# Strided values, a copy, code alignment and the order of loads in the first half of a fused attention kernel

**Profiler page.** One profiled execution on the slowest core, in us unless ns is written; L12 is line 12 of the kernel. 1 busy time (PEld: TensorE's weight loads), 2 busy tenths in 40 slices (PEclk: granted clock), 3 DMA queues, 4 the chain that ended last, 5 costly groups with the idle time before them and its releaser, 6 DMA issues.

```text
span 514.6 us, 15233 instructions
## 1 busy us (share of the span) xinstructions
PE 506.7 (98%) x6109; PEld 467.8 (91%) x6109; DVE 374.1 (73%) x895; ACT 313.7 (61%) x834; POOL 136.5 (27%) x170
## 2 busy tenths in 40 slices
PE   8899999999999999999999999999999999999997
PEld 6577999999999999999999999898998899889985
DVE  4769986775766667657575499699689918986990
ACT  3479379098197296295493484378378527855752
POOL 8029984262022361022372251600000000000000
PEclk9899999999999999999999999999999999999999
DMA  9983334354243253242213604122204020410003
GB/s 200 241 247 55 68 85 69 62 161 64 52 101 73 86 122 60 77 68 60 79 48 109 265 5 160 70 103 105 83 2 161 15 89 1 160 71 14 1 1 102
DMA packets 102171, 46.24 MB, mean 90 GB/s; under 512 B 91476, under 2 KB 91604, under 8 KB 102100
## 3 DMA queue, kind: packets, MB, share of 16 engines
q1 hardware_dynamic: 97150, 37.62, 28.4%
q0 software_dynamic: 2208, 6.98, 3.8%
q10 hardware_dynamic: 2742, 0.66, 0.8%
HBM read 32.26 MB, written 12.98 MB: 88 GB/s over the span
## 4 chain that ended last, share of the span: by engine, by line
PE 82%; DVE 10%; ACT 4%; issue 3%; DVEq 0%
PE ps L911 20%; PE ps L757 7%; PE ps L758 7%; PE ps L759 7%; PE ps L854 6%; PE ps L856 6%; PE ps L857 6%; PE ps L808 5%; PE ps L809 5%; PE ps L810 5%; PE ps L620 2%; PE ps L682 2%; ACT sm L946 2%; PE ps L743 1%; PE ps L663 1%
## 5 line engine op out<-in xcount | busy, mean ns | idle before, releaser
L550 POOL TENSOR_TENSOR k_lo<-k,k_hi 128x288 fp32r<-128x288 f32 x64 | 59.5, 938 | 118.7 <-ACT k_hi L969 118.7
L808 PE MATMUL ps<-k_hi,wb_hi 128*128 128x288 f32 x256 | 76.1, 297 | 0.0
L809 PE MATMUL ps<-k_lo,wb_hi 128*128 128x288 f32 x256 | 75.5, 295 | 0.0
L810 PE MATMUL ps<-k_hi,wb_lo 128*128 128x288 f32 x256 | 75.4, 295 | 0.0
L854 PE MATMUL ps<-x_hi,wi_hi 128*128 128x288 f32 x224 | 66.1, 295 | 1.1 <-DVE x2s L1325 1.0
L757 PE MATMUL ps<-xk_hi,wa_hi 128*128 128x288 f32 x224 | 67.0, 299 | 0.0
L856 PE MATMUL ps<-x_lo,wi_hi 128*128 128x288 f32 x224 | 66.3, 296 | 0.0
L758 PE MATMUL ps<-xk_lo,wa_hi 128*128 128x288 f32 x224 | 66.1, 295 | 0.0
L759 PE MATMUL ps<-xk_hi,wa_lo 128*128 128x288 f32 x224 | 66.0, 295 | 0.0
L911 PE MATMUL ps<-wb_hi,g_hi 128*128 128x512 f32 x144 | 56.9, 395 | 0.0
L911 PE MATMUL ps<-wb_lo,g_hi 128*128 128x512 f32 x144 | 56.9, 395 | 0.0
(11 more groups left out here) (130 smaller groups left out, 1265.7 us busy)
## 6 DMA issues: line engine op xcount, KB each, us to landing
x_raw<-x2d SPq DMA_DIRECT2D x12, 576.0 KB, 5.6
x2d<-xt POOLq DMA_DIRECT2D x8, 576.0 KB, 3.8
out_dram<-ob SPq DMA_DIRECT2D x16, 256.0 KB, 2.1
raw<-in_q_dram SPq DMA_DIRECT2D x96, 36.0 KB, 1.9
raw<-in_k_dram SPq DMA_DIRECT2D x96, 36.0 KB, 1.9
x2d<-x2s SPq DMA_DIRECT2D x4, 576.0 KB, 3.7
wk_raw<-in_moe_w_k_dram SPq DMA_DIRECT2D x4, 512.0 KB, 7.7
wv_raw<-in_moe_w_v_dram SPq DMA_DIRECT2D x4, 512.0 KB, 6.2
```

What stands on the lines that cost most here:

```text
L550: nc.gpsimd.tensor_tensor(k2_lo[:, m], k2[:, m % K2RING], k2_hi[:, m].bitcast(F32), ALU.subtract).then_inc(k2_done, 1)
L808: nc.tensor.matmul(dst, wb_hi[:, f, cols], k2_hi[:, f, :], start=(f == 0), stop=False)
L809: nc.tensor.matmul(dst, wb_hi[:, f, cols], k2_lo[:, f, :], start=False, stop=False)
L810: mm = nc.tensor.matmul(dst, wb_lo[:, f, cols], k2_hi[:, f, :], start=False, stop=(f == FT - 1))
```

**Starting point.**

| what | us |
|---|---|
| median of 3 runs (range) | 516.87 (516.04 to 517.5) |
| the profiled execution's own time | 516.37 |
| its span in the trace | 514.6 |
| TensorE matmul busy in the span | 506.7 (98%) |
| VectorE, ScalarE busy | 374.1, 313.7 |
| granted TensorE clock, share of full speed, 8 to 16 us | 1.00 |
| the same, 16 to 18 and 18 to 20 us | 0.58, 0.57 |
| the same, 20 to 40 us | 1.00 |

**Computes.**

```python
scores = scale * np.matmul(q, k.transpose(0, 1, 3, 2))          # q, k, v: (4, 8, 576, 64)
mask_local = (rel >= 0) & (rel < 32)                            # heads 0-3
mask_strided = (rel >= 0) & (pos[None, :] % 32 == pos[:, None] % 32)   # heads 4-7
attn = softmax(np.where(masks, scores, -1e9))
x = heads_side_by_side(attn @ v)                                # (4, 576, 512)
x_prev = shifted_by_one_position(x)
xk = mu_k * x + (1 - mu_k) * x_prev
xr = mu_r * x + (1 - mu_r) * x_prev
x2 = sigmoid(xr @ w_r) * (np.maximum(xk @ w_k, 0) ** 2 @ w_v)   # w_k: 512 x 1024
h = np.maximum(x2 @ w_in, 0)
out = (h * sigmoid(conv3(h, conv_w))) @ w_out
```

**Change tried.** In half 0 the six loads of the last head's strided v go ahead of the w_k loads; the last two of the four w_k loads wait for `const_turned`. TensorE's program is aligned (`addr_align(256)`) ahead of the constants' transpose; the filling matmuls between are 12 and 6 instead of 6 and 4; `values(0, 2)` comes ahead of the first w_k products. The copy of the second local block is ScalarE's, behind `exps(0, 2)`, and VectorE runs `normalize(0, 2)` in its place, ahead of `mix_k(0, 0)`.

```diff
--- before.py
+++ after.py
@@ -76,6 +76,7 @@
     K2RING = 4
     LOW_COLS = 256
     WARM_START, WARM_COLS, WARM_SLOT = 26, 224, 4
+    FETCH = 256
 
     REST = S % P
     NT = (S // P, S // P + 1)
@@ -427,10 +428,13 @@
             load_rows(sp, 0, 0, True)
             load_v_local(sp, 0, 0)
 
+            load_v_strided(sp, 0, 0, range(HG - 1, HG), vs_head)
             for i in range(WK_IN):
+                if i == WK_IN // 2:
+
+                    sp.wait_ge(const_turned, 1)
                 src, raw_w, _, _ = weights1[i]
                 sp.dma_start(raw_w, src).then_inc(w1_loaded[i], 16)
-            load_v_strided(sp, 0, 0, range(HG - 1, HG), vs_head)
             for strided in (False, True):
                 for T in range(2):
                     load_rows(sp, 1, T, strided)
@@ -825,17 +829,17 @@
             turn_runs(True)
             keep_warm(WARM_SLOT)
             scores(0, 2)
+            pe.addr_align(FETCH)
             pe.wait_ge(const_loaded, 16 * 3)
             nc.tensor.transpose(ps[:, BC, CC:CC + CR], rows_c[:, :], ident[0:CR, 0:CR]).then_inc(const_turned, 1)
-            keep_warm(WARM_SLOT + WARM_SLOT // 2)
+            keep_warm(3 * WARM_SLOT)
             values(0, 0)
             values(0, 1)
-            keep_warm(WARM_SLOT)
-            for m in range(EARLY_M):
-                plain_w_k(m, (0,))
+            keep_warm(WARM_SLOT + WARM_SLOT // 2)
             values(0, 2)
-            for m in range(EARLY_M):
-                plain_w_k(m, range(1, EARLY_T))
+            for t in range(EARLY_T):
+                for m in range(EARLY_M):
+                    plain_w_k(m, (t,))
 
             for h in range(NH):
                 for slot in range(SLOTS):
@@ -1023,6 +1027,10 @@
             act.wait_ge(const_turned, 1)
             nc.scalar.copy(cols_c[:, :], ps[:, BC, CC:CC + CR]).then_inc(const_copied, 1)
             exps(0, 2)
+
+            act.wait_ge(o_done, 2)
+            nc.scalar.copy(xT[:, 0:PAIRS, 1 + Q * SET_L:1 + HALF],
+                           ps[:, BS:BS + PAIRS, 0:Q * (TILES_L - SET_L)]).then_inc(o_copied, 1)
 
             act.wait_ge(o_done, block_at(1))
             for pair, which in ((0, 1), (1, 0), (1, 1)):
@@ -1380,10 +1388,9 @@
             normalize(0, 0)
             normalize(0, 1)
             copy_out(0, 0)
-            copy_out(0, 1)
+            normalize(0, 2)
             dve.wait_ge(const_copied, 1)
             mix_k(0, 0)
-            normalize(0, 2)
             mix_k(0, 1)
 
             dve.wait_ge(o_done, block_at(1))
```

**Predicted.** TensorE, busy 506.7 of 514.6 us, was taken as the bound. Its stream would be ahead by about 20.37 - 19.15 = 1.2 us, some lost to transfers or clock, leaving 1.1 us: 515.8 us, range 514.7 to 518.0.

**After the run.** About level: a run takes 0.46% more time than it did.

The changed kernel takes 519.48 us (median of 22 runs, 516.92 to 522.19) against 516.88 us (22 runs, 515.54 to 519.53) of the kernel before: the ratio is 1.0046, with a 95% interval of 1.0034 to 1.0058. It is slower by about 2.4 us. The profiled execution took 520.8 us, with a span of 519.0 us against 514.6; it is 1.3 us above its kernel's median, so the 4.4 us between the two traces are more than the change costs in the median.

What follows compares the result with a forecast made beforehand.

Steps and rivals of the forecast that it cites:

- TensorE bounds the kernel and the gain is how much sooner its stream begins: Whole kernel: TensorE busy 506.7 of 514.6 us, hardly pausing from the first w_k product at 20.37 us; an earlier start gains.
- the stop of 2.18 us in the filling matmuls: At 13.18 us, no semaphore named: read as TensorE waiting for its own instructions behind the w_k transfers; not all gain.
- the alignment puts the boundary ahead of the constants' transpose: Start of the kernel: the aligned boundary of TensorE's instructions was to lie ahead of that transpose; no size given.
- ScalarE and VectorE would have the strided values ready near 19.15 us: Before the products: exponentials finished at 17.53 us, normalization taking 1.57 us, so the strided block's values can start near 19.15 us.
- the values then run through and the first product starts near 20.3 us: Strided values take about 1.02 us while VectorE mixes x for 1.16 us; first product near 20.3 us, values already done.
- the issue of half of w_k behind the constants' transpose: Start of the kernel: putting half of w_k there should let TensorE's instructions arrive sooner; no separate size given.
- a late transfer or the clock would take only some of the gain: At the stream's start: of about 1.2 us lead these may take some, leaving 1.1 us expected.
- The strongest way to the other side: Stop ahead of transpose, late constants, low clock, twelve slow filling matmuls: stream about 2 us later, 518.9 us; slower chance 0.14.

**Why the prediction was wrong.**

**The main cause.** The change brings TensorE's strided values forward to 19.23 us, but its own program did not come with them: in the profiled run it stood for 2.82 us, from 19.61 to 22.44, for the next packet of its code. Nothing else was awaited there, and the granted clock then went from 1.00 to 0.71 and 0.50, the lower of its two levels (1.2 instead of 2.4 GHz), just as the w_k products began. The changed kernel with the last two w_k loads held back until 17 us instead of 13.4 has the same program without the stop and shows what it cost: it came to the second half's rows at 25.20 us, the changed kernel at 29.80, the kernel before at 26.73. Of the 4.60 us between the first two, 3.24 lie before the first w_k product (20.25 against 23.49 us), nearly all of it the stop, and 1.36 behind it, where the 20 records of the first products took 6.47 us instead of 5.12. That is shown for the profiled runs. It does not follow that the change would pay without the stop: this kernel's median is 519.9 us, as the same edit holds back all later loads and other waits take its place, and all five variants that kept the strided values ahead took 518.58 to 520.9 us, each with a wait for something else or a shorter one for code.

**That TensorE bounds the kernel and the gain is how much sooner its stream begins: right for the change, but only half of the rule.** The span got 4.4 us longer with 3.07 us of it already there at the second half's rows. A stream that begins sooner must also stay unbroken: with the two w_k loads held back until 17 us TensorE was 1.53 us ahead of the kernel before at these rows and 4.7 us behind at the end, as it waited for the second half's v and for ScalarE.

**That the stop of 2.18 us in the filling matmuls is a wait for instructions: right.** The instruction queue brings 48 packets of 16,384 bytes, and one was moved at 13.0 us, ahead of the resumption at 15.36. The Trainium skill, "Advanced Engine Details and Errata", section "ISA Cache", gives a line of 16 KB as 256 instructions; the trace agrees, with 256 instructions of TensorE between the changed kernel's two stops. That the alignment puts the boundary ahead of the constants' transpose was right too: the first stop stands there, with 0.83 us. The stop had cost the kernel before less than its length: VectorE had the first local block ready only at 15.40 us, and TensorE began its values at 16.34, so it put them off by at most 0.94 us; the clock that fell behind it made them take 2.28 us instead of 1.41 in the changed kernel.

**That ScalarE and VectorE would have the strided values ready near 19.15 us: right**, to 0.1 us: TensorE began them at 19.23.

**That the values then run through and the first product starts near 20.3 us: this step failed.** It started at 23.49 us. The prediction took the issue of half of w_k behind the constants' transpose as an end of the wait for code, but it moved the wait: the first code packet came at 10.0 us instead of 13.0, the second at 19.6 instead of 17.4. TensorE entered the block of code ahead of the second packet at 13.14 us and had run through it at 19.61. The second packet had stood in no term of the sum, since in the kernel before no stop came of it. What it waited behind is the loads together and not the two held ones alone: without the hold it came at 19.0 us, with these two loads near 40 us at 18.1, and only where SP issued no load from 11.7 to 17.0 us, and the DMA share fell to 0.14, at 16.4. There the products did start at 20.25 us.

**That a late transfer or the clock would take only some of the gain, about 0.1 us of 1.2: mis-sized.** The stop and its clock are 4.60 us against a lead of 1.53 us at the second half's rows. The strongest way to the other side named a stop ahead of the transpose with a fallen clock, 518.9 us. That is near the measured 519.48 us by luck: in the profiled run the stop ahead of the transpose was 0.83 us, the twelve filling matmuls ran at the full clock (2.73 us), and the loss came in the strided values. The way that was named is real in another kernel: with the strided values put back behind the first products, one profiled run stood 3.02 us ahead of the transpose, filled at a clock of 0.50 and took 521.91 us (that kernel's median is 518.03).

**What no sum from single durations could see.** In the kernel before the transfers do not let up: the DMA share of each 2 us is 0.97 or more from 8 to 32 us. So a need that is moved forward meets whatever is not yet there, and in these kernels the order of the loads chose which:

| kernel | strided values go on at | waiting for | median us |
|---|---|---|---|
| before (values behind the first products) | 22.5 | nothing | 516.88 |
| changed | 22.44 | code, 2.82 us | 519.48 |
| changed, last two w_k loads not held back | 21.90 | code, 0.89 us | 520.9 |
| changed, last two w_k loads near 40 us | 20.67 | code, 0.89 us | 518.58 |
| before with the new order of work | 20.90 | strided v, 2.85 us | 519.36 |
| the same, alignment and filling matmuls too | 21.49 | strided v, 2.02 us | 520.14 |
| changed, last two w_k loads at 17 us | 19.23 | nothing; later 1.57 us for second-half v | 519.9 |

The new order of loads has a price of its own: put alone into the kernel before it takes 518.45 us, ratio 1.0035, as the second half's v is issued from 28.5 us instead of 26.3 and TensorE waits 1.13 us for it, and 0.8 us for ScalarE near 80 us, where the next batch's strided k came late. The new order of work alone takes 519.36 us, ratio 1.0056. Neither part is good by itself, and the prediction had priced neither. The medians do not follow the times in the table: these are of one run each, and each kernel has later waits of its own.

**What stays open.** Each kernel has one profile, and stops differ from run to run: the profiled run of the kernel with the strided values put back is its slowest of 10, that of the kernel without the hold on w_k its fastest of 7. So 2.82 us is the stop of one run of 520.8 us. With 1 MB of w_k out of the way the changed kernel was still 0.28% slower (0.08 to 0.47%), and a code packet came at 18.1 us; which of the other transfers (rows, strided v) delays it was not tried. How much of the median the stop makes up stays open too: no variant takes it away and leaves all other loads as they were.

**What to carry to other kernels.**

Before a stretch of work is moved forward, list all that it will need at the new time, its own instructions and the operands of what follows among it, and read from the trace when each is there: what never waited may only have been late enough. Where the DMA engines are full, holding back one load moves the wait to another consumer; it gains only if that consumer has slack. What a stop costs depends on what else is awaited at its time: of the 2.18 us in the kernel before at most 0.94 put off the first local values, as VectorE had them ready only at 15.40 us, while all of the 2.82 us in the changed kernel put off the first products.

**What the runs showed of the hardware.**

TensorE's own program came in packets of 16,384 bytes that were moved beside the loads. A late one stopped TensorE for up to 3.02 us with nothing in the waits but "issue"; in ten kernels it went on 2.3 to 3.4 us after the packet's start, and two stops of the changed kernel lie 256 instructions apart. With the DMA share near 1 a packet started up to 6.5 us after TensorE had entered the block before it.

Each run lists its mean granted clock, and runs with a lower one took longer on average. In the changed kernel 3 of 22 runs had 0.999 or more (mean 518.15 us), 13 had 0.996 or 0.997 (519.2 us) and 6 had 0.993 or less (521.2 us). Of 59 runs of the kernel before that were timed beside the experiments, 34 had 0.999 or more (516.55 us) and 25 had 0.996 or 0.997 (516.95 us). So the fall of the clock that the profile of before shows from 16 to 20 us, in a run of 0.997, was absent or shorter in over half of its runs, and the change made it the rule: 19 of 22. The step to 0.997 goes with 0.4 us in the kernel before and 1.0 us in the changed kernel, the next one with 2.0 us more; that fits a low clock ahead of the products in the one and in them in the other. The 1.0 us rests on three runs from 516.92 to 520.05 us, so it is not clear of noise, and neither is the 518.15 - 516.55 = 1.6 us by which the changed kernel is slower at the full clock. Which of the two, the low clock or the stop that precedes it, makes a run longer cannot be told from these means.
